# Attention and mixture of experts in one kernel: block means of the values formed in place, and another order of the first three tiles

**Profiler page.** The page is one execution under the profiler, slowest core; times in us unless marked ns, Lnnn a source line. Parts: engine busy times, 40 slices in busy tenths (PEclk is TensorE's granted clock), DMA queues, the critical chain, the costliest instruction groups (busy, mean ns, idle before and its releaser), DMA issues.

```text
span 723.5 us, 10458 instructions
## 1 busy us (share of the span) xinstructions
PE 691.2 (96%) x4065; PEld 574.5 (79%) x4065; DVE 262.8 (36%) x550; ACT 215.6 (30%) x499; POOL 315.0 (44%) x286
## 2 busy tenths in 40 slices
PE   8899769999999999999899999999999999999994
PEld 3467668788888888887889899888888888888883
DVE  6367457531141212311121135845505235052220
ACT  3358655221220312202121212421315113241121
POOL 2325535576988396687879751402031020200002
PEclk9999978999999999999899999999999999999998
DMA  9985332599969295791889597932011020100001
GB/s 268 257 257 177 146 133 88 172 391 394 405 235 396 94 359 214 248 368 46 306 282 363 204 349 285 383 144 59 1 60 57 1 58 1 59 0 1 1 0 58
DMA packets 56350, 132.37 MB, mean 183 GB/s; under 512 B 9352, under 2 KB 11656, under 8 KB 56304
## 3 DMA queue, kind: packets, MB, share of 16 engines
q0 software_dynamic: 28592, 83.83, 32.8%
q1 hardware_dynamic: 27091, 46.74, 20.0%
q10 hardware_dynamic: 621, 1.18, 0.6%
HBM read 104.81 MB, written 25.99 MB: 181 GB/s over the span
## 4 chain that ended last, share of the span: by engine, by line
PE 87%; issue 3%; DMA 2%; another core or an unknown queue 2%; ACT 2%; POOL 1%; DVE 1%; POOLq 0%; SPq 0%; DVEq 0%
PE ps L378 26%; PE ps L380 26%; PE ps L379 26%; PE ps L1522 2%; PE ps L1410 1%; PE ps L1438 1%; PE ps L1455 1%; DMA v_all<-v_all 1%; PE ps L1418 1%; PE ps L1382 1%; PE ps L1447 1%; PE ps L1660 1%; POOL kwin L560 1%; ACT prob L685 1%
## 5 line engine op out<-in xcount | busy, mean ns | idle before, releaser
L539 POOL TENSOR_TENSOR w_lo<-w_raw,w_hi 128x1024 fp32r<-128x1024 f32 x56 | 133.9, 2416 | 21.0 <-DMA w_hi<-in_w_pieces_dram 20.4
L959 DVE SCALAR_TENSOR_TENSOR h_lo<-ps,h_hi 128x448 fp32r<-128x448 f32 (+2 forms) x64 | 36.7, 574 | 203.7 <-ACT h_hi L696 203.7
L378 PE MATMUL ps<-x_hi,w_hi 128*128 128x448 f32 (+2 forms) x256 | 89.6, 350 | 3.5 <-DVE h_lo L959 3.5
L380 PE MATMUL ps<-x_hi,w_lo 128*128 128x448 f32 (+2 forms) x256 | 89.1, 348 | 0.0
L379 PE MATMUL ps<-x_lo,w_hi 128*128 128x448 f32 (+2 forms) x256 | 89.1, 348 | 0.0
L378 PE MATMUL ps<-w_hi,h_hi 128*128 128x512 f32 x216 | 86.8, 402 | 0.0
L696 ACT ACTIVATE h_hi<-ps 128x448 fp32r<-128x448 f32 (+2 forms) x64 | 32.2, 504 | 181.8 <-PE ps L380 172.7
L380 PE MATMUL ps<-w_hi,h_lo 128*128 128x512 f32 x216 | 84.6, 392 | 0.0
L379 PE MATMUL ps<-w_lo,h_hi 128*128 128x512 f32 x216 | 84.5, 391 | 0.0
L639 POOL DMA_INDIRECT out_dram<-osb,ord_i x12 | 11.6, 966 | 151.6 <-ACT osb L842 151.6
L1304 DVE SCALAR_TENSOR_TENSOR sqr<-relu,sbb 128x512 f32<-128x512 f32 x48 | 36.2, 754 | 112.9 <-ACT relu L830 112.2
(11 more groups left out here) (227 smaller groups left out, 1175.0 us busy)
## 6 DMA issues: line engine op xcount, KB each, us to landing
w_raw<-in_w_pieces_dram POOLq DMA_DIRECT2D x56, 512.0 KB, 13.9
w_hi<-in_w_pieces_dram POOLq DMA_DIRECT2D x56, 512.0 KB, 12.7
xb<-x_sorted SPq DMA_DIRECT2D x25, 256.0 KB, 8.0
y_sorted<-ysb SPq DMA_DIRECT2D x25, 256.0 KB
x_sorted<-zrow SPq DMA_DIRECT2D x7, 896.0 KB, 15.4
w_raw<-in_w_pieces_dram SPq DMA_DIRECT2D x8, 512.0 KB, 5.1
w_hi<-in_w_in_dram POOLq DMA_DIRECT2D x8, 512.0 KB, 6.9
w_raw<-in_w_in_dram SPq DMA_DIRECT2D x8, 512.0 KB, 8.0
```

Source lines behind the costliest of these rows:

```text
L378: pe.matmul(acc, l_hi, r_hi, start=start, stop=False, skip_group_check=True)
L380: return pe.matmul(acc, l_lo, r_hi, start=False, stop=stop, skip_group_check=True)
L539: pool.tensor_tensor(piece(w_lo, slot, k), piece(w_raw, slot, k), piece(w_hi, slot, k).bitcast(F32), ALU.subtract).then_inc(pieces_split, 1)
L959: dve.scalar_tensor_tensor(out=lo[:, at, i % FT, 0:rows], in0=ps[:, i % FT, 0:rows], scalar=0.0, in1=hi[:, at, i % FT, 0:rows].bitcast(F32 ...
```

**Starting point.**

- time, median of 3 runs: 729.07 us (728.04 to 733.49)
- profiled execution: 725.18 us, span 723.5 us
- TensorE busy: 691.2 us (96% of the span)
- VectorE, ScalarE, GpSimd busy: 262.8, 215.6, 315.0 us
- TensorE on the chain that ended last: 87%
- granted TensorE clock, mean: 0.974 of full speed

**Task.**

```python
# attention with a window and block summaries: B, H, S, D = 2, 8, 768, 64
k_sum = k.reshape(B, H, 24, 32, D).max(axis=3)
v_sum = v.reshape(B, H, 24, 32, D).mean(axis=3)
scores_l = where(|i - j| < 16, q @ k.T * scale, -1e9)
scores_s = q @ k_sum.T * scale + log(32)
a = softmax(concatenate([scores_l, scores_s], -1))
x = a @ concatenate([v, v_sum], axis=2)           # -> 1536 tokens x 512
# mixture of experts: 8 experts, 512 -> 1024 -> 512, top 2
logits = x @ w_gate
noisy = logits + log1p(exp(x @ w_noise)) * noise
top2 by noisy, their softmax as weights
out[token] += weight * (relu(x @ w1[e]) @ w2[e])
# feed-forward, 512 -> 2048 -> 512
out = (s * relu(out @ w_in) ** 2 + b) @ w_out
```

**Change tried.** Each of the 12 products of `means` now writes to partitions 96 to 127 of one bank, with an `amean` of 12 slices that puts the two means of a window in their own columns, and the accumulation runs over all 12. `vs_sb`, `sel` and the collecting product are gone, with the copies that belong to them. The values of batch 0 come in four transfers instead of two, each with a semaphore, and `means(0)` takes them in the order 0, 2, 1, 3. VectorE writes the means of windows 0 and 1 of batch 0 one by one, and GpSimd copies them to windows 2 to 5; the DMA writes 6 to 11. `turn_probs(1)` stands ahead of `means(0)`, four warm-up products are left out, and the turns of tiles 0 to 2, `values` and `logits` have another order. ScalarE makes `x_to_logits` of the first two tiles behind its copy of the probabilities.

```diff
@@ -88,9 +87,9 @@
 HGROUPS = KF // FT
 R_U, R_Y, R_D, R_R, R_C, R_LN, R_SP, R_N, R_L, R_P = range(10)
 MASK_ROWS = HALF + 5
-MEAN_BANKS = ((6, 7), (2, 1))
+MEAN_BANK = (7, 2)
 KEY_SUMS_AT = (2, 3, 3, 4)
-MEANS_BY_DVE = (4, 1)
+COPIED = (6, 1)
 
 
 def row_tiles(rows):
@@ -387,11 +384,12 @@
             sp.dma_start(msk[0:80, :], masks[0:80, 0:4 * P]).then_inc(m_in, 16)
             load_queries(sp, 0, 0)
             sp.dma_start(ident[:, :], consts[:, 0:P]).then_inc(id_in, 16)
-            load_windows(sp, 0, 0, HPB // 2, v_in[0])
+            load_windows(sp, 0, 0, 3, v_quarter[0])
+            load_windows(sp, 0, 3, 6, v_quarter[1])
             load_queries(sp, 0, 1)
             sp.dma_start(wg[:, :, :], w_gate.rearrange("(k p) e -> p k e", p=P)).then_inc(g_in, 16)
-            load_windows(sp, 1, 0, HPB - 1, v_in[1])
-            load_last_window(sp, 1, v_in[1])
+            load_windows(sp, 1, 0, HPB - 1, v_in)
+            load_last_window(sp, 1, v_in)
             load_keys(sp, 1)
             load_queries(sp, 1, 0)
             load_queries(sp, 1, 1)
@@ -553,7 +551,7 @@
                     for p in range(PAIRS):
                         pool.wait_ge(k_in[b][p], 16)
                 if s == 4:
-                    pool.wait_ge(rows_copied, 1)
+                    pool.wait_ge(rows_copied, 2)
                 pool.wait_ge(scores_done, s - 1)
                 for j in range(2):
                     at = tt * P + j * HALF
@@ -561,11 +559,12 @@
                                        ALU.mult).then_inc(pool_win_ready, 1)
 
             def spread_means(b):
-                pool.wait_ge(rows_ready, b + 1)
+                pool.wait_ge(rows_ready, 2 + b)
                 if b == 0:
                     pool.wait_ge(pool_win_ready, 4)
-                    pool.tensor_copy(v_all[0][SUMS:COLS, 2:4, :], v_all[0][SUMS:COLS, 0:2, :]).then_inc(rows_copied, 1)
-                for part, (fro, to) in enumerate(((MEANS_BY_DVE[b], 6), (6, HPB))):
+                    for at in (2, 4):
+                        pool.tensor_copy(v_all[0][SUMS:COLS, at:at + 2, :], v_all[0][SUMS:COLS, 0:2, :]).then_inc(rows_copied, 1)
+                for part, (fro, to) in enumerate(((6, HPB),) if b == 0 else ((1, 6), (6, HPB))):
                     pool.dma_start(v_all[b][SUMS:COLS, fro:to, :],
                                    v_all[b][SUMS:COLS, 0, :].unsqueeze(1).broadcast_to([NSUM, to - fro, DM])
                                    ).then_inc(means_in[b][part], 16)
@@ -723,8 +717,9 @@
             act.wait_ge(init_ready, 2)
             act.activation(gate[:, :], zrow[:, 0:NT], ACT.Copy)
             act.wait_ge(k_in[0][PAIRS - 2], 16)
-            load_windows(act, 0, HPB // 2, HPB - 1, v_rest_in)
-            load_last_window(act, 0, v_rest_in)
+            load_windows(act, 0, 6, 9, v_quarter[2])
+            load_windows(act, 0, 9, HPB - 1, v_quarter[3])
+            load_last_window(act, 0, v_quarter[3])
             key_windows(0)
             key_windows(1)
             exps(0)
@@ -732,13 +727,14 @@
             for s in range(NT):
                 if s == 1:
                     exps(2)
-                if s >= 1:
+                    act.wait_ge(pv_done, 1)
+                if s >= 3:
                     x_to_logits(s)
                 act.wait_ge(turned, 2 * s + 2)
                 act.activation(probT[0:COLS, 4:8, :], ps[0:COLS, 5, :].rearrange("p (h n) -> p h n", n=P),
                                ACT.Copy).then_inc(probT_odd, 1)
-                if s == 3:
-                    copy_means(1)
+                if s in (1, 2):
+                    x_to_logits(s)
                 if s in ends:
                     noise_exp(ends[s])
                 if s + 1 < NT and s != 1:
@@ -905,7 +900,7 @@
                 dve.wait_ge(c_in, 16)
                 first = cst[:, C_TRI + PAD:C_TRI + PAD + 2 * BLK:BLK]
                 link(dve.tensor_tensor(edge[:, :], cst[:, C_TRI + PAD + BLK:C_TRI + PAD + 3 * BLK:BLK], first, ALU.subtract))
-                for r in range(HPT):
+                for r in range(HPB):
                     w = dve.tensor_scalar(amean[:, r, 2 * r:2 * r + 2], edge[:, :], 1.0 / BLK, None, ALU.mult)
                 w.then_inc(amean_ready, 1)
                 dve.tensor_copy(tri[:, :], cst[:, C_TRI:C_TRI + P]).then_inc(tri_ready, 1)
@@ -927,19 +922,9 @@
                 link(dve.tensor_scalar(band[rows, :, SUMS:COLS], src[rows, :, 0:NSUM], SCALE, None, ALU.mult))
                 dve.memset(band[HALF:HALF + 1, :, WKEYS:SUMS], NEVER * SCALE).then_inc(masks_ready, 1)
 
-            def select_rows():
-                dve.wait_ge(id_in, 16)
-                dve.tensor_copy(sel[:, 0:NSUM].rearrange("p (c m) -> p c m", m=NSUM // KD),
-                                ident[:, :].rearrange("p (c m) -> p c m", c=KD)[:, :, 0:NSUM // KD]).then_inc(sel_ready, 1)
-
-            def copy_means(b):
+            def mean_rows(b, w):
                 dve.wait_ge(means_done, b + 1)
-                dve.tensor_copy(vs_sb[:, :], ps[:, MEAN_BANKS[b][0], :]).then_inc(vs_ready, 1)
-
-            def mean_rows(b, at, to):
-                dve.wait_ge(rows_done, b + 1)
-                dve.tensor_copy(v_all[b][SUMS:COLS, at:to, :], bc(ps[SUMS:COLS, MEAN_BANKS[b][1], :], to - at, 1)
-                                ).then_inc(rows_ready, 1)
+                dve.tensor_copy(v_all[b][SUMS:COLS, w, :], ps[SUMS:COLS, MEAN_BANK[b], :]).then_inc(rows_ready, 1)
 
             def split_first(i):
                 dve.wait_ge(early_hi, i + 1)
@@ -1072,15 +1056,15 @@
                 dve.tensor_copy(probT[0:COLS, 0:4, :], ps[0:COLS, 4, :].rearrange("p (h n) -> p h n", n=P)).then_inc(probT_even, 1)
                 if s == 0:
                     maxima(2)
-                    copy_means(0)
-                    mean_rows(0, 0, 2)
+                    mean_rows(0, 0)
+                    mean_rows(0, 1)
                 for p in range(PAIRS):
                     if s == KEY_SUMS_AT[p]:
                         summary(1, p)
                 if s in (TPB - 2, TPB - 1):
                     key_sums(s + 2)
-                if s == 4:
-                    mean_rows(1, 0, 1)
+                if s == 3:
+                    mean_rows(1, 0)
                 if s == NT - 1:
                     route_top(2)
                     route_chosen(2)
@@ -1368,9 +1352,7 @@
                 if s >= 2:
                     pe.wait_ge(exps_done, 8 * (s - 1))
                 if s == TPB - 1:
-                    pe.wait_ge(vs_ready, 2)
-                if s == TPB:
-                    pe.wait_ge(rows_ready, 2)
+                    pe.wait_ge(rows_ready, 3)
                 kind = 1 if tt == 0 else 2 if tt == TPB - 1 else 0
                 banks = [ps[:, 2 * (s % 2) + a, :] for a in range(2)]
                 for a in range(2):
@@ -1387,22 +1369,16 @@
             def means(b):
                 if b == 0:
                     pe.wait_ge(amean_ready, 1)
-                if b == 0:
-                    pe.wait_ge(v_in[0], 16)
-                    pe.wait_ge(v_rest_in, 48)
                 else:
-                    pe.wait_ge(v_in[1], 48)
-                for r in range(HPT):
-                    for c in range(KD):
-                        mm = pe.matmul(ps[c * 32:c * 32 + 32, MEAN_BANKS[b][0], :], amean[0:WKEYS, r, :], v_all[b][0:WKEYS, c * HPT + r, :],
-                                       start=(r == 0), stop=(r == HPT - 1), skip_group_check=True)
+                    pe.wait_ge(v_in, 48)
+                for part in (0, 2, 1, 3):
+                    if b == 0:
+                        pe.wait_ge(v_quarter[part], 48 if part == 3 else 16)
+                    for w in range(3 * part, 3 * part + 3):
+                        mm = pe.matmul(ps[SUMS:P, MEAN_BANK[b], :], amean[0:WKEYS, w, :], v_all[b][0:WKEYS, w, :],
+                                       start=(w == 0), stop=(w == HPB - 1), skip_group_check=True)
                 mm.then_inc(means_done, 1)
 
-            def gather_means(b):
-                if b == 0:
-                    pe.wait_ge(sel_ready, 1)
-                pe.wait_ge(vs_ready, b + 1)
-                pe.matmul(ps[SUMS:P, MEAN_BANKS[b][1], :], sel[:, :], vs_sb[:, :], start=True, stop=True).then_inc(rows_done, 1)
             def warm_up(count, bank):
 
                 pe.wait_ge(init_ready, 1)
@@ -1412,6 +1388,9 @@
             def turn_probs(s):
                 if s == 0:
                     pe.wait_ge(id_in, 16)
+                if s == 1:
+                    pe.wait_ge(probT_even, 1)
+                    pe.wait_ge(probT_odd, 1)
                 for a in range(2):
                     pe.wait_ge(exps_done, 8 * s + 4 * (a + 1))
                     for p in range(PAIRS):
@@ -1420,21 +1399,22 @@
 
             def values(s):
                 b, tt = divmod(s, TPB)
-                if tt == 0:
-                    pe.wait_ge(rows_ready, b + 1)
-                if s == 1:
-                    pe.wait_ge(rows_copied, 1)
```

(77 more changed lines are left out.)

**Predicted.** TensorE was taken to bound the kernel, busy 691.2 of 723.5 us. The sum 3.5 + 7.5 - 1.0 = 10 us, with about 1 us coming back, gave 729.1 + 9 = 738 us; range 732 to 743 in 8 cases of 10.

**Effect.** Run time went up by 1.7%.

| | before | after |
|---|---|---|
| time, median of 10 runs each | 727.60 us (724.17 to 733.49) | 740.13 us (738.97 to 743.57) |
| ratio after to before, 95% interval | | 1.0173 (1.0143 to 1.0204) |
| profiled execution, span | 725.18 us, 723.5 us | 740.78 us, 738.9 us |
| first product of the experts starts at | 114.62 us | 132.59 us |
| from there to the end of the span | 608.9 us | 606.3 us |

The change made the kernel slower by 12.5 us. In the profiled executions all of the loss, and somewhat more, is there when attention ends: 18.0 us. The experts' part then takes 2.6 us less.

What follows compares the result with a forecast made beforehand.

Steps and rivals of the forecast that it cites:

- The price of the means: Block-mean products of each batch: twelve into partitions 96 to 127 run one after another, 10 to 11 us per batch.
- Batch 0: First tiles of attention: means end near 33.3 us instead of 26.6, first values at about 34.3; 3.5 us lost.
- Batch 1: Means take 10.2 us for 2.78, 7.5 us more, less 1.0 us for the collecting product.
- What came back: Short waits of the next tiles: about 1 us of the 10 us delay comes back.
- The way to the other side: Means overlap in one group nearly as in four, first values 4 us sooner, 1 us saved in batch 1: 724 us.
- the shorter way to the first values: Behind the means of batch 0: first values at about 34.3 us, against 30.57 before, with means ending near 33.3.

**Why the prediction was right.**

**The main cause.** The twelve products that make the block means of a batch now write to the same 32 output partitions and run one after another: 10.49 us per batch, where four groups in turn took 2.78 us at the same full clock (and 3.88 in batch 0, at a granted clock of 0.70). With as many products of the same size put over four groups again (which leaves out the block means of nine windows), the kernel took 725.9 us instead of 740.1. That is 14.2 us, or 10.6 us if each is set against the kernel before by its ratio (1.0027 and 1.0173); the whole loss is 12.5 us. The Trainium skill, page "TensorE: Matmul & The Clock Gate", section "Part 3: Packing small matmuls — row/col tiling", says that products in different 32-column parts of the array run at once; the trace agrees, with 10.49 to 2.78 us, a factor of 3.8 for four groups. The Trainium skill says in the same section of that page that products start and end in program order; the trace is in line with it, as the values lost their overlap through their order alone, 1.15 to 1.90 us per tile.

**The price of the means, read from the profile before.** The prediction took one product of the same output and columns alone, 1.04 us with 0.85 to 0.95 of it streaming, and set it beside twelve in 2.78 us. From that it forecast 10 to 11 us per batch; it is 10.49. This was its central step, and it held.

**Batch 0.** It forecast the first values at 34.3 us and those of the third tile near 43, a loss of 3.5 us. They came at 34.70 and 44.82, where they had stood at 30.57 and 39.87. The loss is 4.1 and 5.0 us. Of the second figure, 1.4 us are the values of the two tiles before it, at 0.72 us more each, which the forecast did not have.

**Batch 1.** 7.5 us more for the means and 1.0 less for the collecting product were forecast. The trace has 7.7 us more, and the collecting product, 1.05 us, is gone. Ahead of that saving the forecast had 3.5 + 7.5 = 11.0 us of delay; the values of the fourth tile start 14.3 us later (61.91 against 47.64), and 2.2 us of the difference are the values of the three tiles before.

**The step that was missing.** The sum had no term for the values. The diff turns their loops, and the prediction does not speak of it. The turn lets the first half start earlier (TensorE is idle for 0.9 us instead of 1.5 ahead of the first values), and it is the same loss as that of the means in small: eight products in a row in one half of the output partitions, 1.90 us instead of 1.15 per tile. Over twelve tiles TensorE is busy with them 24.7 us instead of 15.5. In time this costs less. With the loops put back the kernel took 737.7 us beside 740.9 on the same chip, 3.2 us (5.2 by the ratios to the kernel before). The same turn made in the kernel before took it from 726.7 to 731.7 us. Of the 9.3 us of busy time that putting the loops back saved, 3.0 came back as idle time ahead of the values.

**What came back.** The forecast gave back about 1 us. Much more did. The two groups together add 14.3 + 9.2 = 23.5 us of busy time. The collecting products (2.1 us) and four warm-up products (1.5 us) fall away, which leaves 19.9 us. The profiled execution shows 15.1 us more of TensorE's busy time, so 4.8 us came back: 2.7 in the experts' part (594.9 to 592.2 us) and the rest in attention. The granted clock goes with it: it was 0.77 from 80 us to the start of the experts before, and 0.87 after. That the clock accounts for the difference was not tried by itself. So the missing term of the values and the return that was put too low offset each other in part. The forecast loss was 9 us and the measured one 12.5; the sum also started from 729.1 us, where the kernel before measured 727.6. That 738 us came so near 740.1 owes something to both, and that is luck; the step of the means is not.

**The way to the other side.** The strongest case against was that products in one group overlap nearly as in four. They do not overlap: twelve products in 10.49 us are 0.87 us each, which is the streaming time that the prediction had put at 0.85 to 0.95. The gain that was to come from the shorter way to the first values is there in its parts (no wait for the copying DMA at the third tile, no collecting product). But with means and values both side by side as before, the kernel with the rest of the change took 724.0 us beside 726.7 of the kernel before, a ratio of 0.998 (0.996 to 1.001).

What stays open: why the experts' part is 2.6 us shorter after the change was not tried. The traces show what goes with it. It took 608.9 us in the kernel before and 609.0 in the kernel with the means put over four groups, and in these two the granted clock was 0.95 and 0.94 from 300 to 350 us. In four other profiles, two of them of the unchanged kernel after, it took 606.3 us, and the clock was 1.00 there; in the remaining two it took 607.4 and 608.2 us, with 0.97 from 350 to 400 us. Nor was it tried what ends the idle times of several engines at once between 90 and 117 us, which the kernels before and after both have.

**What to carry to other kernels.**

Where products are narrower than the array, look at which output partitions neighbours in the instruction list write to: a loop order or a destination that keeps one group of partitions for several products in a row takes away the overlap, with the same number of products and no longer duration of each record. Compare the busy time of a group with what its products take one after another. Here that was 0.87 us for 512 columns and 1.87 / 16 = 0.117 us for 64, so about 1.7 to 1.8 ns per column in float32 at the full clock; a group that is busy for clearly less than its columns times this lives on overlap (values: 16 x 64 columns, 1.15 us), and any edit of its loops has that price. A copy or a product saved behind such a group has to be worth more than the overlap: here 1.0 us of collecting had bought 7.7.

**What the runs showed of the hardware.**

A record of one product says nothing of overlap. The entries of the values have a median of 222 ns in both kernels, with 15.5 us of busy time in the kernel before and 24.7 in the kernel after.

The gain went with the number of groups in the two cases here: at the full clock, four groups of 32 output partitions gave 10.49 / 2.78 = 3.8, two of 64 gave 1.90 / 1.15 = 1.65 by the merged stretches, or 1.83 / 1.08 = 1.69 from the start of the values to that of the next group.

A saving of TensorE's time went with a lower granted clock at the end of attention in two pairs of kernels and with a higher one in a third. With the means side by side the granted clock in the last third of attention was 0.67 with the short values and 0.82 with the long ones. In the kernel after it was 0.88 and 0.95 from 80 to 115 us. In the kernel before it went the other way, 0.77 and 0.72, so no rule follows. Each of these is one execution. All are means over stretches at the two levels of 1.2 and 2.4 GHz; the long values take 3.31 us at the first and 1.90 at the second.

The start of the same work moves between executions: the means of batch 0 began at 23.33 and at 22.20 us in two executions of the same kernel, ahead of anything that the edits touch. Starts of two traces are best compared from a common point behind the first transfers.
